# Moving the second expert's weight split, the norm roots and part of the padding in a convolution with two expert layers

**Profile.** How to read it: one execution, slowest core, us unless ns; L and a number is a source line. 1 busy time by engine, 2 the same in 40 slices (tenths; PEclk the granted TensorE clock), 3 DMA queues, 4 the chain that set the end, 5 groups by cost and what they waited for, 6 DMA issues and landing times.

```text
span 1150.6 us, 28292 instructions
## 1 busy us (share of the span) xinstructions
PE 1100.6 (96%) x8192; PEld 1054.8 (92%) x8193; DVE 766.5 (67%) x2250; ACT 559.3 (49%) x1532; POOL 467.0 (41%) x592
## 2 busy tenths in 40 slices
PE   5999999899999999999889999999999999999996
PEld 3777769899999999998889999999999999999996
DVE  6577757777777877778575656656565565565553
ACT  2445523345243434443355656656565565565553
POOL 1177776212121212121234544445445454454443
PEclk9999979999999999999899999999999999999998
DMA  5554624413313313033034231314114113111111
GB/s 170 146 180 149 202 95 167 130 30 95 99 37 93 79 54 102 24 107 90 23 100 114 56 102 47 113 49 112 49 42 113 49 44 111 49 48 49 49 49 39
DMA packets 63797, 99.43 MB, mean 86 GB/s; under 512 B 10147, under 2 KB 49786, under 8 KB 63632
## 3 DMA queue, kind: packets, MB, share of 16 engines
q1 hardware_dynamic: 42000, 48.28, 14.8%
q0 software_dynamic: 21760, 50.69, 14.8%
HBM read 64.47 MB, written 34.97 MB: 86 GB/s over the span
## 4 chain that ended last, share of the span: by engine, by line
PE 77%; DVE 13%; issue 5%; DVEq 2%; DMA 1%; SPq 1%; ACT 0%; POOL 0%; POOLq 0%
PE ph L1144 32%; PE py L1155 21%; PE py L1160 10%; PE ph L1760 2%; PE ph L1761 2%; DVE h_lo L904 2%; PE py L1791 1%; DVE xrow L1618 1%; PE pt L1133 1%; DVE y_sum L964 1%; PE py L1790 1%; PE py L1789 1%; DVE w1s L444 1%; PE ph L1797 1%; PE pt L1134 1%
## 5 line engine op out<-in xcount | busy, mean ns | idle before, releaser
L1155 PE MATMUL py<-w2s,h_hi 128*128 128x384 f32 x1472 | 441.8, 364 | 1.1 <-DVE h_lo L904 1.1
L1144 PE MATMUL ph<-xa_hi,w1s 128*128 128x256 f32 x1472 | 387.6, 285 | 8.4 <-issue 5.0
L662 ACT ACTIVATE h_hi<-ph 128x512 fp32r<-128x512 f32 x368 | 217.9, 592 | 316.1 <-PE ph L1144 314.8
L1160 PE MATMUL py<-w2s,h_lo 128*128 128x192 f32 x1472 | 346.9, 256 | 1.8 <-DVE h_lo L904 1.7
L904 DVE SCALAR_TENSOR_TENSOR h_lo<-ph,h_hi 128x512 fp32r<-128x512 f32 x368 | 249.4, 689 | 124.6 <-ACT h_hi L662 117.0
L1144 PE MATMUL ph<-xb,w1s 128*128 128x256 f32 x1472 | 294.4, 281 | 0.0
L1144 PEld LDWEIGHTS ph<-xa_hi,w1s 128*128 128x128 f32 x1472 | 279.2, 190 | 9.8 <-issue 7.7
L1160 PEld LDWEIGHTS py<-w2s,h_lo 128*128 128x128 f32 x1472 | 279.3, 191 | 2.3 <-issue 2.3
L1155 PEld LDWEIGHTS py<-w2s,h_hi 128*128 128x128 f32 x1472 | 271.4, 189 | 2.7 <-issue 2.7
L1144 PEld LDWEIGHTS ph<-xb,w1s 128*128 128x128 f32 x1472 | 226.7, 189 | 0.0
L1144 PE MATMUL ph<-xa_lo,w1s 128*128 128x256 f32 x736 | 206.8, 281 | 0.0
(11 more groups left out here) (270 smaller groups left out, 1550.9 us busy)
## 6 DMA issues: line engine op xcount, KB each, us to landing
xg<-bucket_rows POOLq DMA_DIRECT2D x89, 202.0 KB, 2.8
w2raw<-in_moe_w SPq DMA_DIRECT2D x16, 768.0 KB, 7.0
w1raw<-in_moe_w SPq DMA_DIRECT2D x16, 512.0 KB, 3.9
w1raw<-in_moe_w SPq DMA_DIRECT2D x32, 256.0 KB, 5.0
work<-in_x SPq DMA_DIRECT2D x4, 1440.0 KB, 7.4
work<-in_x SPq DMA_DIRECT2D x4, 1344.0 KB, 7.9
bucket_rows<-fill SPq DMA_DIRECT2D x24, 202.0 KB, 2.7
xg_rest<-bucket_rows POOLq DMA_DIRECT2D x58, 64.0 KB, 2.6
```

What stands on the lines that cost most here:

```text
L662: act.activation(h_hi[:, 2 * q:2 * q + 2, :], ph[q][:, :].rearrange("p (c t) -> p c t", c=2), ACT.Relu).then_inc(layers[l]["h_high"], 1)
L1144: ins = pe.matmul(to, w, v[:, :], start=n == 0, stop=n == len(parts) - 1)
L1155: return pe.matmul(py[s][:, 0:2 * D], h_hi[:, f, t], w2s[:, slot, f, :, :].rearrange("p c d -> p (c d)"), start=f == 0, stop=f == FC - 1)
L1160: return pe.matmul(py[s][:, 0:D], h_lo[:, f, t], w2s[:, slot, f, 0, :], start=False, stop=False)
```

**Timings so far.**

| what | from the page and the trace |
|---|---|
| TensorE busy | 1100.6 us, 96% of the span |
| VectorE, ScalarE, GpSimd busy | 766.5, 559.3, 467.0 us |
| granted TensorE clock, mean | 0.983 |
| attention ends, ahead tiles run | first product of the first tile at 173.14 us, second tile's at 185.00 us |
| w1 pieces' low part in group 6, VectorE | 0.69 us each |
| w2 pieces' low part in group 6, VectorE | 0.76 us, then 1.23 us for two |
| idle of VectorE before the second tile's `finished` (L964 at 195.44 us) | 1.17 us |
| roots of the early tiles, GpSimd (L592) | 565.85 us, then VectorE's L1038 at 567.21 us after 2.04 us idle |
| padding stores of the second layer, SyncE (L1412) | nine issues from 577.61 us |

**Computes.**

```python
# x: (4, 3584, 192); 8 heads, 7 taps; N = 14336 tokens, D = 192, E = 8 experts, F = 1024
w = softmax(weight, axis=-1)                                  # per head, over 7 taps
x = einsum('hk,bskhg->bshg', w, windows_of(zero_padded(x)))   # causal convolution

# first expert layer: only tokens with x @ w_skip > 0
e = argmax(x @ w_gate);  g = softmax(x @ w_gate)[e]
out = x + g * (relu(x @ w1[e]) @ w2[e])                       # other tokens: out = x

# second expert layer: all tokens, router on normalised rows
e = argmax((x / |x|) @ (emb / |emb|).T / tau);  g = softmax(...)[e]
out = g * (relu(x @ w1[e]) @ w2[e])
```

**Modification.** The split of expert 1's weights leaves attention group 6. Their load is issued later, after the ahead padding. ScalarE makes the high parts after the first ahead tile, VectorE the low part of w1 before `finished` of that tile, and the low part of w2 after the marking in the second ahead tile. The squares of the early tiles' rows move from the start of the second layer to the end of ScalarE's ahead tiles, and GpSimd's roots (one `pow`) move to its ahead part. Of the second layer's nine padding stores the last four are issued by GpSimd, the other five by SyncE; GpSimd's store of the first early tile's results moves behind the first two gathers.

```diff
+        BY_POOL = (0, 4)
-        WEIGHTS = (4, 6)
+        WEIGHTS = 6
...
     # first_layer_pool
             gather(pool, 0, 1, 1)
             row(2)
+            pool.wait_ge(layers[1]["squares"], EARLY)
+            pool.tensor_tensor(early_nrm[:, :, :].rearrange("p t s -> p (t s)"),
+                               early_sqr[:, :, :].rearrange("p t s -> p (t s)"), half[:, :], ALU.pow) \
+                .then_inc(layers[1]["norm_root"], EARLY)
...
     # second_layer_pool
-            pool.wait_ge(L["squares"], EARLY)
-            pool.tensor_tensor(early_nrm[:, :, :].rearrange("p t s -> p (t s)"),
-                               early_sqr[:, :, :].rearrange("p t s -> p (t s)"), half[:, :], ALU.pow) \
-                .then_inc(L["norm_root"], EARLY)
             pool.wait_ge(before["placed"], full0 * 2 + odd0 + NA)
...
-            results(0, 0)
-
+            pool.wait_ge(L["fills_known"], 1)
+            for e in range(FILLS[1] - BY_POOL[1], FILLS[1]):
+                at = pool.value_load(fill_at[1][0:1, e:e + 1], min_val=0, max_val=NB * CAP - TILE)
+                pool.dma_start(rows[bass.ds(at, TILE), :].rearrange("(p s) r -> p (s r)", s=SUB), fill[:, :]) \
+                    .then_inc(L["filled_too"], 16)
...
-            pool.wait_ge(L["filled"], 16 * FILLS[1])
+            pool.wait_ge(L["filled"], 16 * (FILLS[1] - BY_POOL[1]))
+            pool.wait_ge(L["filled_too"], 16 * BY_POOL[1])
             gather(pool, 1, EARLY, 0)
             gather(pool, 1, EARLY + 1, 1)
+            results(0, 0)
...
     # first_layer_act
             tile(0, 0, after_a_row=False)
+            act.wait_ge(w_raw, 2 * (16 * NW))
+            split_high(act, 1)
             for j in range(1, NA):
                 tile(j, j % 2)
+            for t in range(EARLY):
+                squares_of(act, early_tile(t), early_sqr[:, t, :], y_out[t])
...
     # second_layer_act
             T = early_tile(0)
-            for t in range(EARLY):
-                squares(early_tile(t), early_sqr[:, t, :], y_out[t])
...
     # first_layer_dve
             early_dve(dve)
+            split_low1(dve, 1, 1)
             finished(0, 0, Chain(dve, a_first))
             for j in range(1, NA):
...
                 mark_row(dve, j, par, chain)
+                if j == 1:
+                    split_low2(dve, 1, 1)
...
     # sync
-            sp.wait_ge(w_ready, 1)
-            load_weights(sp, moe_w1, moe_w2, 1)
...
-                for e in range(FILLS[l]):
+                for e in range(FILLS[l] - BY_POOL[l]):
...
+            sp.wait_ge(w_ready, 1)
+            load_weights(sp, moe_w1, moe_w2, 1)
             sp.wait_ge(a_pad, 16 * NA)
```

More of the change, by code:

```diff
@@ L329, in conv_attention_two_moe_layers @@
         layers = [{n: sem(f"layer{l}_{n}") for n in (
-            "counted", "table_chain", "fills_known", "filled", "rows_known", "tiles_known",
+            "counted", "table_chain", "fills_known", "filled", "filled_too", "rows_known", "tiles_known",
             "early0", "early1", "early2", "loaded0", "loaded1", "transposed", "x_high", "x_low", "hidden", "h_high", "h_low", "product",
@@ L454, in conv_attention_two_moe_layers, with piece_of_weights @@
         assert len(PIECES) == STEPS
-        def piece_of_weights(e, k):
+        def piece_of_weights(k):
             a, b = PIECES[k]
@@ L459, in piece_of_weights, with piece_high @@
                 f = slice(b * (F // 2), (b + 1) * (F // 2))
[L460 to L464, removed]
+                return w1raw[:, a, f], w1s[:, 0, 0, a, f], w1s[:, 0, 1, a, f]
+            return w2raw[:, a:b, :], w2s[:, 0, a:b, 0, :], w2s[:, 0, a:b, 1, :]
+        def piece_high(act, k):
+            raw, high, _ = piece_of_weights(k)
             ins = act.activation(high, raw, ACT.Copy)
@@ L469, in piece_high, with piece_low @@
                 ins.then_inc(w_hi, WP)
-        def piece_low(dve, e, k):
-            raw, high, low = piece_of_weights(e, k)
+        def piece_low(dve, k):
+            raw, high, low = piece_of_weights(k)
             if k < STEPS - 1:
-                dve.wait_ge(w_first, e * (STEPS - 1) + (k + 1))
+                dve.wait_ge(w_first, k + 1)
             else:
-                dve.wait_ge(w_hi, (e + 1) * WP)
+                dve.wait_ge(w_hi, WP)
             ins = dve.tensor_tensor(low, raw, high.bitcast(fp32), ALU.subtract)
@@ L678, in next_high, with squares_of @@
                     split_high2(act, second % 2)
+        def squares_of(act, T, lengths, to):
+            act.wait_ge(*T.load)
+            for s in range(SUB):
+                ins = act.activation(to[:, s, :], T.x[:, s, 0:D], ACT.Square,
+                                     accum_out=lengths[:, s:s + 1])
+            ins.then_inc(layers[1]["squares"], 1)
         def first_layer_act(act):
@@ L713, in second_layer_act @@
             L = layers[1]
[L715 to L720, removed]
             def tile_middle_part(T):
@@ L767, in tile @@
                 h_high(act, 1, T.j, 0)
-                squares(T, g_sqr)
+                squares_of(act, T, g_sqr, squared)
                 h_high(act, 1, T.j, 1)
@@ L1465, in _ @@
             for l in range(2):
-                sp.wait_ge(layers[l]["filled"], 16 * FILLS[l])
+                sp.wait_ge(layers[l]["filled"], 16 * (FILLS[l] - BY_POOL[l]))
         @block.gpsimd
@@ L1569, in _ @@
                         exponentials(g - 1)
-                    if g in WEIGHTS:
-                        e = WEIGHTS.index(g)
+                    if g == WEIGHTS:
                         if k == 0:
-                            act.wait_ge(w_raw, (e + 1) * (16 * NW))
-                        piece_high(act, e, k)
+                            act.wait_ge(w_raw, 16 * NW)
+                        piece_high(act, k)
                 if g + 1 < NG:
@@ L1731, in _ @@
                         place(g - 1)
-                    if g in WEIGHTS and k >= 1:
-                        piece_low(dve, WEIGHTS.index(g), k - 1)
+                    if g == WEIGHTS and k >= 1:
+                        piece_low(dve, k - 1)
             route = Chain(dve, a_rt, (NG - 1) * ROUTE)
```

**Outcome.** The kernel now needs 0.52% less time.

The changed kernel took 1142.45 us (median of 15 runs, 1139.77 to 1147.59) against 1149.23 us for the kernel before on the same chips (15 runs). The ratio is 0.9948, with a 95% interval from 0.9931 to 0.9964: about 6 us faster, or half a per cent.

A forecast was written before the change was run, and what follows sets the result against it. TensorE was taken to bound the kernel, busy 1100.6 of 1150.6 us, so only waits and clock could be earned. Terms: 1.5 - 1.4 + 2.0 + 1.4 + 1.0 = 4.5 us, so 1146 us, range 1139.5 to 1151.

The forecast's parts named there:

- The roots: Layer change: without the roots before VectorE's gate work, marking comes 2 us earlier; TensorE's `run` wait shrinks 2.5 to 0.5: 2.0 us.
- The padding: Layer change: four of SyncE's nine fills on GpSimd start the gather about 4 us earlier; the 1.4 us `xg_rest` wait goes.
- The clock: With less idling of TensorE the clock may dip less: 1 us gained.
- The attention group 6: Seventh attention group: the second expert's pieces leave ScalarE and VectorE, which stood full at 3.91 of 4: 1.5 us back.
- The ahead tiles: First two ahead tiles: w2's low half, about 1.9 us on VectorE, only half falls into idle time: 1.4 us lost.
- a fall of the clock in these tiles: Slower case: VectorE's extra ahead-tile work holds up three tiles, clock falls: 6 us lost against 4 gained, 1153 us.
- The half clock at the end of the attention: Half clock (0.50 at 160 us) belongs to the last attention group, which the change leaves alone: nothing counted.

**Why the prediction was right.**

The forecast was 1146 us, 4.5 us faster, within 1%; measured were 1142.45 against 1149.23 us, ratio 0.9948. Its main idea, a gain at the layer change where TensorE waits, was right. Three of its terms were mis-sized, and that the sum came near is in part luck: 1.5 us for the attention that did not come stood against a cost in the ahead tiles that was smaller than counted, and the clock at the layer change gave some three times its 1 us.

**The main cause.** The gain is made at the layer change, by the early roots and the shared padding together, and neither part gives it alone. With both and the weight split left where it was, the kernel took 1143.0 us against 1148.7 us (ratio 0.9941). The roots alone gave 0.9995, the padding alone 0.9986, together 0.2% where the pair gave 0.6%. Two chains meet there. One is VectorE's: the roots stood before its gate work, that before the marking of the last row, and TensorE waited 2.5 us for the marking. The other is the padding's: from the computed addresses it took 18.1 us to the gathered tile (577.4 to 595.5 us) in the kernel before, and still 18.5 us with the roots alone, since the nine stores were issued one behind the other, 9.67 us in all. Removing the first chain's wait alone let TensorE run on into the second: its wait for the gather rose from 1.4 to 3.9 us. With both parts the addresses came earlier and the padding chain shrank to 15.5 us in the whole change, and the layer change fell from 47.64 to 40.45 us (41.11 us without the moved weights). Alone, the roots shortened it to 44.99 us and the padding to 45.68 us, and the stretch behind it was 1.5 and 1.4 us longer.

**The roots: 2 us of waiting, from 2.5 to 0.5 us.** Exactly so: 0.5 us after the change. What the sum did not see is that this term depends on the other; it was added as though each part paid by itself.

**The padding: the gather some 4 us earlier, and its wait of 1.4 us gone.** Counted from the addresses, the gather's second half was issued after 15.5 us before, after 12.2 us with the padding shared alone and after 12.8 us in the whole change, so 2.7 to 3.3 us earlier. The wait fell to 0.9 us in the whole change, to 0.2 us with roots and padding alone, so the term was worth 0.5 to 1.2 us. With the padding shared but the weights unmoved, a new wait of 1.0 us for `h_lo` in the first tile behind gave part of it back; the sum had no term for that.

**The clock: 1 us.** This was the term most mis-sized. TensorE's busy time in the layer change, for the same products, fell from 41.92 to 38.66 us with roots and padding, 3.3 us, and to 37.36 us in the whole change. The profile of before had three falls to half clock there. Two of them come from the waits: with the waits filled by products of no use, the clock stayed at full there, though nothing that TensorE waited for came earlier. The kernel was not faster for it (ratio 1.0002), because the padding chain took the time up: its gather was waited for 2.7 instead of 1.4 us. Here, then, a fall cost its time only where no other chain was waiting behind it. The third fall, right behind the entry of the second layer, stayed with roots and padding, and is missing only in the one profile of the whole change; that the change removes it is not shown. The Trainium skill, in "TensorE: Matmul & The Clock Gate", Part 1 (the HAM clock gate), says that the gate has two levels, half and full, and follows how busy the array has been. The traces agree: each fall is to 0.50, and values between are means over a stretch that holds both. The Trainium skill, on the same page, section "HAM oscillation", tells of a matmul kernel whose waits for transfers make the array start cold; the 3.9 us wait for the gather with the roots alone did that here (0.85 and 0.72 in the windows from it on), the 2.7 us wait for the gather with the two earlier waits filled did not (1.00).

**The attention group 6: 1.5 us back.** Nothing came back. The last wait of TensorE before the attention's tail ended at 155.80 us before and at 156.00 us after the change, although the seven pieces had left ScalarE and VectorE, 4.7 us of work on VectorE alone. VectorE was as full without them (3.84 of 4 us from 140 us on, 3.91 before). That it was busy was taken for its holding TensorE up. Only behind the attention may the split matter: where the clock stayed up, the first ahead tile waited 1.3 to 3.1 us for its load in the five profiles with the split in its old place, and not at all in the profile of the whole change. Whether the moved split does that was not tried.

**The ahead tiles: 1.4 us lost.** Less, as far as the wait goes: VectorE's low half of w2 stood where the forecast put it and took 1.7 us (1.9 forecast), and the wait for `h_lo` in the third ahead tile rose from 1.1 to 1.6 us, 0.5 us. The forecast also named what would make the kernel slower, a fall of the clock in these tiles. The profile of the whole change has one, behind that wait (0.62 from 196 to 200 us), but so have the kernels with the roots alone (0.71 from 200 us on) and with the two waits filled (0.63), with the weight split in its old place and waits of 0.9 and 1.0 us, and the moved weights alone have none behind 1.4 us. So it is not shown to be the change's. The attention's and the ahead tiles' terms were meant to cancel, and the kernel with the moved weights alone has a profile of the same span as before, 1150.6 us. Its median was 1.6 us lower (ratio 0.9978, 0.9962 to 0.9995); where that comes from stays open.

**The half clock at the end of the attention: not counted.** Rightly. The profile of the whole change doesn't have it, and its first tile starts at 166.07 us instead of 173.14 us, so it looks like 7 us of gain. But the moved weights alone had the half clock (0.50 at 160 us), and the roots alone, with the attention of before, did not (1.00). It varies from run to run. The 11.1 us between the two first profiles are these 7.1 us and the 7.2 us of the layer change, less 2.7 us by which the first expert layer was longer and 0.4 us behind the layer change; the medians differ by 6.8 us.

**On issuing stores from two engines.** The Trainium skill, in "DMA: Bandwidth & Descriptors", section "Issuing engines are not separate DMA queues", says that starting transfers on several engines saves only the time to initiate them, usually small beside the transfer. For one store the trace agrees: an issue with its address load took 1.1 us (9.67 us for nine), its landing 2.89 us. For nine in a row it does not: their issues took three times as long as the last landing, and with four of them on GpSimd SyncE's five took 4.94 us.

**Left open.** The profile of the whole change has a wait of 2.0 us for nothing that the trace shows at the entry of the first layer's loop (219 us), with a fall to half clock behind it. Neither the kernel with roots and padding alone nor the one with the moved weights alone has it. Whether it belongs to the change was not tried.

**What to carry to other kernels.**

Where two chains end at nearly the same wait, cost the change with both shortened and with each alone: a wait that is taken away is handed to the next chain, and only the pair pays. Small dependent transfers whose addresses are loaded one by one can be bound by their issue and not by their landing; here a second issuing engine then helped. Compare medians of timed runs before reading a clock difference between two single profiles as the work of a change.

**What the runs showed that was not expected.**

TensorE's clock fell behind shorter waits than had been thought of: in the kernel before behind the 2.5 us for `run`, and, some 12 us later, behind 1.7 us for `h_lo`; in the changed kernel behind 1.6 us for `h_lo` in the third ahead tile (0.62 from 196 to 200 us). Filling the first two with products kept it at full, without any gain in time (ratio 1.0002). But the length of a wait does not tell: the clock stayed at 1.00 behind 0.5 and 1.5 us at the layer change of the changed kernel, and behind 2.7 us for the gather once the two earlier waits were filled. And one program's time moved by 8 us from run to run, along with its clock: the kernel before took 1146.41 us at a mean clock of 0.993 and 1154.45 us at 0.984.
